# Expert tiles: rows loaded by channel quarter and turned by a VectorE block transpose

**Profile.** One profiled execution on the slowest core, in us unless ns is written; L12 is line 12 of the kernel. 1 busy time (PEld: TensorE's weight loads), 2 busy tenths in 40 slices (PEclk: granted clock), 3 DMA queues, 4 the chain that ended last, 5 costly groups with the idle time before them and its releaser, 6 DMA issues.

```text
span 1078.3 us, 23935 instructions
## 1 busy us (share of the span) xinstructions
PE 1030.6 (96%) x10139; PEld 905.9 (84%) x10139; DVE 463.0 (43%) x1035; ACT 204.2 (19%) x384; POOL 314.2 (29%) x424
## 2 busy tenths in 40 slices
PE   7689998999998999999999999998899999999996
PEld 6478988979997899989998999997678787878784
DVE  6727463384566547473738343545011111111110
ACT  4513122121411241123212111110101001010100
POOL 1458703830197008710682000101311110101010
PEclk9669998999999999999999999999999999999998
DMA  7703212220602050024000072003255221011110
GB/s 162 204 20 80 58 29 54 67 61 2 118 1 55 9 109 11 1 62 74 17 1 33 11 262 110 31 3 145 89 211 210 92 98 38 29 38 37 38 37 12
DMA packets 65082, 73.26 MB, mean 68 GB/s; under 512 B 23023, under 2 KB 53457, under 8 KB 64960
## 3 DMA queue, kind: packets, MB, share of 16 engines
q1 hardware_dynamic: 57616, 47.86, 18.1%
q0 software_dynamic: 6912, 23.89, 6.1%
q10 hardware_dynamic: 464, 0.20, 0.1%
HBM read 55.64 MB, written 12.09 MB: 63 GB/s over the span
## 4 chain that ended last, share of the span: by engine, by line
PE 82%; DVE 5%; POOL 5%; DMA 3%; issue 3%; ACT 1%; SPq 0%; POOLq 0%; DVEq 0%
PE x2p L1127 19%; PE hp L1099 18%; PE x2p L1250 13%; PE hp L1260 13%; PE att L1052 4%; PE att L1043 4%; PE att L1068 2%; PE att L986 2%; PE att L1063 2%; DMA late<-in_w_out 2%; POOL arena L313 2%; POOL arena L309 2%; PE hp L1233 1%; PE hp L986 1%; DVE late L789 1%
## 5 line engine op out<-in xcount | busy, mean ns | idle before, releaser
L1099 PE MATMUL hp<-xt,win 128*128 128x256 f32 x1152 | 261.4, 385 | 1.6 <-DVE arena L705 1.6
L1099 PEld LDWEIGHTS hp<-xt,win 128*128 128x128 f32 x1152 | 218.3, 192 | 31.6 <-issue 1.7
L1127 PE MATMUL x2p<-wb,late 128*128 128x200 f32 x1344 | 235.9, 334 | 0.6 <-DVE late L789 0.6
L1127 PEld LDWEIGHTS x2p<-wb,late 128*128 128x128 f32 x1344 | 226.7, 190 | 3.4 <-DVE late L789 0.9
L1250 PEld LDWEIGHTS x2p<-arena 128*128 128x128 f32 x1152 | 133.9, 194 | 6.9 <-ACT arena L675 0.8
L1250 PE MATMUL x2p<-arena 128*128 128x128 f32 x1152 | 134.2, 277 | 0.6 <-ACT arena L675 0.6
L1260 PE MATMUL hp<-arena 128*128 128x384 f32 x384 | 127.8, 486 | 0.0
L587 ACT COPY late<-hp 128x512 f32<-128x512 f32 x96 | 56.1, 584 | 321.9 <-PE hp L1099 321.9
L789 DVE SCALAR_TENSOR_TENSOR late<-late 128x512 f32<-128x512 f32 x96 | 76.8, 800 | 75.8 <-ACT late L587 75.2
L1260 PEld LDWEIGHTS hp<-arena 128*128 128x128 f32 x384 | 71.1, 190 | 44.5
L543 POOL DMA_INDIRECT out<-arena,token x28 | 27.9, 998 | 263.3 <-DVE arena L955 247.5
(11 more groups left out here) (164 smaller groups left out, 957.7 us busy)
## 6 DMA issues: line engine op xcount, KB each, us to landing
arena<-in_w SPq DMA_DIRECT2D x6, 1536.0 KB, 16.1
arena<-in_w POOLq DMA_DIRECT2D x6, 1536.0 KB, 9.1
arena<-slots SPq DMA_DIRECT2D x29, 201.0 KB, 2.4
arena<-in_qt SPq DMA_DIRECT2D x12, 384.0 KB, 6.5
xt<-arena SPq DMA_DIRECT2D x69, 48.0 KB, 2.0
late<-in_w_out SPq DMA_DIRECT2D x4, 768.0 KB, 8.6
win<-in_w_in SPq DMA_DIRECT2D x6, 512.0 KB, 4.1
win<-in_w SPq DMA_DIRECT2D x2, 1536.0 KB, 8.2
```

What stands on the lines that cost most here:

```text
L1099: ins = pe.matmul(hp[:, m % 2, j * PAIR_T:(j + 1) * PAIR_T], win[:, k, f * P:(f + 1) * P], xt[:, (2 * g + pair) % 3, k, :], start=(k == 0) ...
L1127: ins = pe.matmul(x2p[:, (NPR * pr + i) % 2, 0:HALF_N], held, wb[:, i, m, :], start=(m == 0), stop=(m == HB - 1))
```

**Starting point.**

| | before |
|---|---|
| time, median of 3 runs | 1080.45 us (1079.91 to 1082.07) |
| profiled execution | 1080.13 us, span 1078.3 us |
| TensorE (PE) busy | 1030.6 us, 96% |
| VectorE (DVE) busy | 463.0 us, 43% |
| ScalarE (ACT) busy | 204.2 us, 19% |
| GpSimd (POOL) busy | 314.2 us, 29% |
| granted TensorE clock, mean | 0.972 |
| chain that ended last | PE 82%; DVE 5%; POOL 5%; DMA 3% |
| expert loop | from about 757 us to the end |

**Task.**

```python
# x: [3072, 384] from the dense network; w1: [8, 384, 1024]; w2: [8, 1024, 384]
logits = x @ w_gate
e_idx = np.argmax(logits, axis=1)            # one expert for each token
gate_w = softmax(logits)[np.arange(N), e_idx]
eom = 1.0 / (1.0 + np.exp(-(x @ w_output_gate)))
for e in range(E):
    mask = e_idx == e
    h = np.maximum(x[mask] @ w1[e], 0.0)
    ye = h @ w2[e]
    out[mask] = gate_w[mask, None] * eom[mask, e, None] * ye
```

**Change tried.** The row load becomes four DMAs, one for each quarter of 96 channels, and a fifth for the two marks. Quarter q of all 128 rows lands on partitions 32q to 32q+31, so that a transpose within 32x32 blocks, which VectorE does in one instruction, yields channels on partitions. The order of channels on the partitions is now another, and so `w1` of every expert is loaded in four pieces that match it (five DMAs for each expert instead of two), on the sync queue and on GpSimd's. TensorE's transposes and ScalarE's copies of them and of the marks are gone; VectorE does the turn and the copy of the marks, behind the token and weight copies of the tile before and in front of its own scaling of the output.

```diff
--- before.py
+++ after.py
@@ -71,6 +71,8 @@
             ([(h * D, (h + 1) * D)] if h * D // P == ((h + 1) * D - 1) // P
              else [(h * D, ((h + 1) * D) // P * P), (((h + 1) * D) // P * P, (h + 1) * D)])]
 XT_DMAS = 16 * len(XT_PARTS)
+TILE_DMAS = 16 * (NB + 1)
+EXPERT_DMAS = 16 * (NB + 1)
 FIRST_MOVES = 5
 KT_DMAS = 16 * (1 + 4 * NB)
 QT_DMAS = 16 * 2
@@ -188,8 +190,10 @@
         w2_sb = [w[:, KD * F2:].rearrange("p (m n) -> p m n", m=NF2) for w in wx]
         tiles = arena[:, (NW - 1) * (KD * F2 + NF2 * DM):]
         h2 = tiles[:, 0:NF2 * P].rearrange("p (m t) -> p m t", m=NF2)
-        xrow = tiles[:, 1024:1024 + ROW]
+        xq = tiles[:, 1024:1024 + DM].rearrange("p (t k i) -> p t k i", t=NB, k=KD)
+        xmark = tiles[:, 1024 + DM:1024 + DM + 2]
         xt2 = tiles[:, 1536:1536 + DM].rearrange("p (k t) -> p k t", k=KD)
+        QW = DM // NB
         y_sb = tiles[:, 2048:2048 + DM]
         mark = sb("mark", [P, 2])
         weight = sb("weight", [P, 1])
@@ -279,7 +283,7 @@
         rows_scattered = sem("rows_scattered"); rows_free = sem("rows_free")
         plan_step = sem("plan_step"); pads_scattered = [sem("pads_scattered0"), sem("pads_scattered1")]
         w_loaded = [sem(f"w_loaded{i}") for i in range(NE)]
-        tile_loaded = sem("tile_loaded"); transposed = sem("transposed"); xt2_ready = sem("xt2_ready")
+        tile_loaded = sem("tile_loaded"); xt2_ready = sem("xt2_ready")
         h2_mm = sem("h2_mm"); relu_lo = sem("relu_lo"); relu_hi = sem("relu_hi")
         y_mm = sem("y_mm"); y_ready = sem("y_ready"); mark_copied = sem("mark_copied"); mark_taken = sem("mark_taken"); y_free = sem("y_free"); stored = sem("stored")
         pool_passed = sem("pool_passed"); passed = sem("passed"); act_passed = sem("act_passed"); pe_passed = sem("pe_passed")
@@ -335,6 +339,20 @@
         def rank_bank(i):
 
             return x2p[:, 1, :] if i < NG - 1 else hp[:, 0, :]
+
+        def load_expert(eng, e):
+
+            for q in range(NB):
+                eng.dma_start(w1_sb[e % NW][q * BS:(q + 1) * BS, :, :],
+                              w1[e, q * QW:(q + 1) * QW, :].rearrange("(k i) f -> i k f", k=KD)).then_inc(w_loaded[e], 16)
+            eng.dma_start(w2_sb[e % NW], w2[e].rearrange("(m p) n -> p m n", p=P)).then_inc(w_loaded[e], 16)
+
+        def load_tile(eng, first):
+
+            for q in range(NB):
+                eng.dma_start(xq[q * BS:(q + 1) * BS, :, :, :].rearrange("j t k i -> j t (k i)"),
+                              slots[first, q * QW:(q + 1) * QW].rearrange("(t j) c -> j t c", t=NB)).then_inc(tile_loaded, 16)
+            eng.dma_start(xmark, slots[first, MARKS:ROW]).then_inc(tile_loaded, 16)
 
         def experts_tiles(eng, e):
 
@@ -427,8 +445,7 @@
             for e in range(NW):
                 if e == NW - 1:
                     wait(h_mm, 2 * HB * NG)
-                sp.dma_start(w1_sb[e], w1[e].rearrange("(k p) f -> p k f", p=P)).then_inc(w_loaded[e], 16)
-                sp.dma_start(w2_sb[e], w2[e].rearrange("(m p) n -> p m n", p=P)).then_inc(w_loaded[e], 16)
+                load_expert(sp, e)
 
             sp.wait_ge(plan_step, PLAN)
             first_tiles = experts_tiles(sp, 0)
@@ -441,12 +458,12 @@
                 with sp.Fori(0, count) as j:
                     i = j + begin
                     sp.wait_ge(mark_copied, i + 1)
-                    sp.dma_start(xrow, slots[bass.ds(j * P + e * REGION, P), :]).then_inc(tile_loaded, 16)
+                    load_tile(sp, bass.ds(j * P + e * REGION, P))
                 begin = end
 
             sp.wait_ge(mark_copied, begin + 1)
-            sp.dma_start(xrow, slots[(NE - 1) * REGION:(NE - 1) * REGION + P, :]).then_inc(tile_loaded, 16)
-            sp.wait_ge(tile_loaded, begin * 16 + 16)
+            load_tile(sp, slice((NE - 1) * REGION, (NE - 1) * REGION + P))
+            sp.wait_ge(tile_loaded, begin * TILE_DMAS + TILE_DMAS)
             sp.sem_inc(passed, 1)
 
         @block.gpsimd
@@ -546,8 +563,7 @@
                     pool.sem_inc(y_free, 1)
                 begin = end
                 if e + NW < NE:
-                    pool.dma_start(w1_sb[e % NW], w1[e + NW].rearrange("(k p) f -> p k f", p=P)).then_inc(w_loaded[e + NW], 16)
-                    pool.dma_start(w2_sb[e % NW], w2[e + NW].rearrange("(m p) n -> p m n", p=P)).then_inc(w_loaded[e + NW], 16)
+                    load_expert(pool, e + NW)
 
         @block.scalar
         def _(act):
@@ -670,17 +686,9 @@
                         exps(gg)
             exps(NG)
 
-            def copy_xt2(i):
-                act.wait_ge(transposed, i + 2)
-                act.copy(xt2, hp[:, 1, 0:DM].rearrange("p (k t) -> p k t", k=KD)).then_inc(xt2_ready, 1)
-                if not isinstance(i, int):
-                    act.wait_ge(mark_taken, i)
-                act.copy(mark[:, :], xrow[:, MARKS:ROW]).then_inc(mark_copied, 1)
-
             act.wait_ge(plan_step, PLAN)
             first_tiles = experts_tiles(act, 0)
             act.sem_inc(mark_copied, 1)
-            copy_xt2(0)
             begin = 0
             for e in range(NE):
                 count, end = first_tiles if e == 0 else experts_tiles(act, e)
@@ -688,7 +696,6 @@
                     i = j + begin
                     act.wait_ge(h2_mm, i * 2 + 2)
                     act.activation(h2[:, NF2 // 2:, :], x2p[:, 1, :].rearrange("p (m t) -> p m t", m=4), ACT.Relu).then_inc(relu_hi, 1)
-                    copy_xt2(i + 1)
                 begin = end
 
         @block.vector
@@ -938,7 +945,13 @@
             step(dve.tensor_copy(ends_i[:, :], ntile2[:, :]))
             assert n[0] == PLAN, n[0]
 
+            def turn_tile():
+                dve.transpose(xt2.rearrange("p k (t j) -> p t k j", t=NB), xq).then_inc(xt2_ready, 1)
+
             first_tiles = experts_tiles(dve, 0)
+            dve.wait_ge(tile_loaded, TILE_DMAS)
+            turn_tile()
+            dve.tensor_copy(mark[:, :], xmark).then_inc(mark_copied, 1)
             begin = 0
             for e in range(NE):
                 count, end = first_tiles if e == 0 else experts_tiles(dve, e)
@@ -950,7 +963,11 @@
                     dve.wait_ge(y_free, i + 1)
                     dve.tensor_copy(token[:, :], mark[:, 1:2])
                     dve.tensor_copy(weight[:, :], mark[:, 0:1]).then_inc(mark_taken, 1)
+                    dve.wait_ge(h2_mm, i * 2 + 2)
+                    dve.wait_ge(tile_loaded, i * TILE_DMAS + 2 * TILE_DMAS)
+                    turn_tile()
                     dve.wait_ge(mark_taken, i + 1)
+                    dve.tensor_copy(mark[:, :], xmark).then_inc(mark_copied, 1)
                     dve.wait_ge(y_mm, i + 1)
                     dve.tensor_scalar(y_sb, hp[:, 0, 0:DM], weight[:, 0:1], None, ALU.mult).then_inc(y_ready, 1)
                 begin = end
@@ -1227,21 +1244,13 @@
             ranks(NG)
             keep_busy(5, wb_flat[:, 0:P], wb_flat[:, 0:512])
 
-            def transpose_tile(i):
-                pe.wait_ge(tile_loaded, i * 16 + 16)
-                for k in range(KD):
-                    ins = pe.transpose(hp[:, 1, k * P:(k + 1) * P], xrow[:, k * P:(k + 1) * P], ident[:, :])
-                ins.then_inc(transposed, 1)
-
             pe.wait_ge(plan_step, PLAN)
             first_tiles = experts_tiles(pe, 0)
-            pe.sem_inc(transposed, 1)
             keep_busy(4, wb_flat[:, 0:P], wb_flat[:, 0:512])
-            transpose_tile(0)
             begin = 0
             for e in range(NE):
                 count, end = first_tiles if e == 0 else experts_tiles(pe, e)
-                pe.wait_ge(w_loaded[e], 32)
+                pe.wait_ge(w_loaded[e], EXPERT_DMAS)
                 with pe.Fori(0, count) as j:
                     i = j + begin
                     pe.wait_ge(xt2_ready, i + 1)
@@ -1251,7 +1260,6 @@
                                             xt2[:, k, :], start=(k == 0), stop=(k == KD - 1))
                         if m % 4 == 3:
                             ins.then_inc(h2_mm, 1)
-                    transpose_tile(i + 1)
                     for m in range(NF2):
                         if m == 0:
                             pe.wait_ge(relu_lo, i + 1)
```

**After the run.** The kernel now needs 0.51% less time.

The changed kernel takes 1075.21 us (median of 6 runs, 1073.37 to 1079.40), and the kernel before, timed with it, 1081.40 us (median of 6). The ratio is 0.9949, 95% interval 0.993 to 0.9967: faster by about 5.5 us by the ratio, where 8.8 us had been forecast. The profiled execution of after took 1079.40 us (span 1077.7 us), the slowest of the six, so stretches of it are compared and not its span.

The account below looks back on a forecast made before the run. TensorE was taken to set the expert stage's pace. Transposes 8.9 us plus stall 1.35 minus first load 1.5 gave about 8.8 us less, 1080.45 to 1071.7 us, range 1069.8 to 1075.5.

Parts of the forecast that it names:

- The transposes are worth 8.9 us: Expert loop, TensorE: removing the row transposes saves 27 times 0.33 = 8.9 us on the path.
- Tile 1's rows no longer hold up tile 0's second layer: Start of the expert loop: tile 1's late transposes no longer stand before tile 0's second layer, saving 1.35 us.
- the first load costs 1.5 us more: Exposed first tile load: four more issues of 0.33 us each, 1.3 us, and small packets; charged 1.5 us.
- The turn fits beside the second layer: Expert loop, VectorE: the 0.8 us turn ends within the 5.16 us second layer, with about 3.8 us left.
- The strongest opposing case: Expert loop: late stores and rows delay turns some 3 us on about four tiles; 1083 us, chance of slower 0.06.
- What makes the stores late: Weight fetches in the loop: GpSimd's five transfers instead of two and 384-byte tile-load packets make stores land late.

**Why the prediction was right in direction and too large.**

The main cause of the measured outcome: TensorE sets the pace of the expert loop, and taking the transposes out of its stream shortens each period from 10.85 to 10.52 us. With only the transposes left out of the kernel before, 27 periods took 284.04 instead of 292.88 us, 8.84 us less. The changed kernel gained 5.5 us (ratio 0.9949, 0.993 to 0.9967), not 8.8, because output stores queued behind the expert weights landed late and the turn, VectorE's block transpose of the next tile's rows, waited for them, and because its last stretch grew by 1.0 us.

Point by point:

- **The transposes are worth 8.9 us.** Right: 8.84 us.
- **Tile 1's rows no longer hold up tile 0's second layer, 1.35 us, and the first load costs 1.5 us more.** Right in sum, forecast at 0.15 us lost. The first product came 1.8 and 2.0 us later than before, counted from the first store of padding rows (9.26 and 9.48 against 7.44 us): the four more issues took 2.06 us and not the 1.3 us forecast. The 1.9 us that TensorE had spent in front of tile 0's second layer, 1.35 waiting and 0.55 on transposes, were gone. So that second layer started 16.52 and 16.66 us after the padding store, against 16.52.
- **The turn fits beside the second layer, with about 3.8 us to spare.** This step failed. It put the turn behind a copy of the token numbers that waits for the previous output store, and took the time of that copy, 1.7 us after the first-layer products ended, from the kernel before. Of that kernel's 28 tiles this was the latest one, so the tile was well chosen. The margin was nearer 3.4 than 3.8 us, as the second layer ends 0.33 us sooner without the transposes, and the turn took 0.58 us instead of 0.8; neither would have mattered. What failed is that the time was kept for the kernel after. The same change slows the fetch of the weights, and the store queued behind a fetch lands 9.3 and 9.9 us after its issue at the worst, not 5.0 us. At the two tiles that were held up the copy came 4.32 and 5.55 us after the products in one trace, 4.66 and 6.14 us in the other, and TensorE lost 1.76 and 4.35 us.

  Of the 4.35 us, 1.9 are not waiting but slower products: after a wait of 1.84 us the granted clock fell to 0.50 for part of them. With the turn moved ahead of that wait, and stores landing as late as without the move, the loop lost 0.5 us, to rows that were loaded beside a weight fetch and landed up to 11.67 us after their issue. The kernel with the turn moved took 1071.46 instead of 1074.44 us, but its trace also had the first products at full clock, 1.6 us that are not shown to come from the move.

  The strongest opposing case in the prediction named this very chain at 3 us for each of four tiles; it belonged into the sum, at about a quarter of that (3.1 us, the mean of the two traces, of 12).
- **What makes the stores late** was thought of as five issues instead of two and 384-byte packets of rows. The packets are cleared: with whole rows in one DMA stores still landed up to 8.6 us after issue, and TensorE still waited for two. The weight pieces are shown: alone in the kernel before they raised the longest landing from 5.0 to 8.4 us, and with w1 in one DMA in the changed kernel it was 6.0 us and no tile waited. While w1 comes in pieces the DMA engines are as busy as before and move 221 to 230 GB/s instead of 415; w2, in one DMA behind the pieces, moved 344. Each piece writes 32 partitions, where the whole transfer wrote 128. The Trainium skill, page "SBUF — State Buffer", section "Door 1: The DMA port swizzle (why `[64,N]` ≈ `[32,N]`)", says that a transfer into partitions 0 to 31 reaches 8 of the 16 SBUF ports; by that, an estimate from the page and the 415 GB/s would be about 208. The traces agree roughly, with 221 to 230. No run here tells the number of partitions apart from the number of DMAs.
- **Nothing was forecast for the end.** The stretch from the last products to the end of the span is 10.03 to 10.09 us in the three kernels traced with w1 of experts 4 to 7 in one DMA, and 10.95 to 11.05 us in the five traces with it in pieces, also where the pieces were the only edit. So they cost 1.0 us there; the last store itself landed in 2.4 us in both, and how the rest comes about is open.

The terms (transposes, start, waits in the loop, end) add up as 8.84 - 1.76 - 1.01 = 6.1 us in one trace and 8.84 - 0.14 - 4.35 - 0.92 = 3.4 us in the other, around the 5.5 us timed. In the first trace the early part, untouched by the change, ended 5.46 us later than before, and 4.09 us earlier in the second; single traces of this kernel can't be compared by their spans.

**What to carry to other kernels.**

When an engine takes over work that another engine will wait for, read every wait that stands ahead of the new place in its order, and put the work ahead of those it does not need: here moving one instruction past the wait for a store cut the loop's loss from 1.8 and 4.4 us to 0.5 us. A duration taken from the trace of before (a landing, a margin) holds only if the change leaves alone what else is in that queue; cutting a large load into pieces for few partitions each changes it. Taking the worst tile of the trace of before is not enough: it showed 1.7 us here, and the worst of the changed kernel 6.1 us.

**What the runs showed of the hardware that was not expected.**

- A weight load cut into four pieces of 32 partitions moved 221 to 230 GB/s with all DMA engines shown busy, against 415 GB/s for one DMA over 128 partitions.
- A short idle time of TensorE can cost more than itself: after 1.84 us of waiting the granted clock fell to 0.50 (1.2 GHz) about a microsecond into the next 48 products, and they took 7.25 instead of 5.36 us. After 1.22 us of waiting it stayed at 1.00, and they took 5.62 us.
- Over the first 48 products of the expert loop the granted clock was 0.66, 0.76 to 0.77 or 1.00 in different traces, and they took 8.34, 7.2 and 5.62 us.
- A load of 1 KB (a tile's marks), issued 2.5 us after a weight fetch began, landed 11.67 us later; the median of these loads in the changed kernel is 1.7 us.
- The same code ended its first 730 us up to 9.6 us apart in two executions (730.51 and 740.06), with a mean granted clock of 0.95 and 0.91 in the first 360 us.
- A 128x384 block transpose took 0.58 us on VectorE, beside 0.33 us of TensorE's time and 0.48 us of ScalarE's copy that it replaced.
